# Attention's end in another order: the early tile's rows turned behind the last y, w2 asked for last, scatters released sooner, and tile 1's first steps and two small DVE tasks moved

**Trace summary.** One profiled execution on the slowest core, in us unless ns is written; L12 is line 12 of the kernel. 1 busy time (PEld: TensorE's weight loads), 2 busy tenths in 40 slices (PEclk: granted clock), 3 DMA queues, 4 the chain that ended last, 5 costly groups with the idle time before them and its releaser, 6 DMA issues.

```text
span 846.6 us, 15716 instructions
## 1 busy us (share of the span) xinstructions
PE 815.0 (96%) x5624; PEld 740.5 (87%) x5624; DVE 452.4 (53%) x715; ACT 379.8 (45%) x742; POOL 138.3 (16%) x170
## 2 busy tenths in 40 slices
PE   6999987989999999989999999999999999999997
PEld 6888866989999999988889888888888888888887
DVE  7989894868776666644444343343333334333332
ACT  5999973746665555544223312232232233223222
POOL 4003042178660000010001100100020010001001
PEclk9999996999999999999999999999999999999999
DMA  9988874879878987622001000200100000000000
GB/s 184 201 161 210 178 232 145 289 272 353 290 226 254 317 297 245 217 58 94 0 1 57 19 2 1 74 0 0 37 37 0 0 37 0 0 0 37 0 0 37
DMA packets 44121, 96.59 MB, mean 114 GB/s; under 512 B 9200, under 2 KB 25072, under 8 KB 43952
## 3 DMA queue, kind: packets, MB, share of 16 engines
q1 hardware_dynamic: 39984, 85.81, 34.7%
q0 software_dynamic: 3840, 9.47, 3.1%
q10 hardware_dynamic: 256, 0.79, 0.4%
HBM read 76.75 MB, written 19.29 MB: 113 GB/s over the span
## 4 chain that ended last, share of the span: by engine, by line
PE 79%; issue 1%; DMA 1%; DVE 1%; POOL 0%; SPq 0%; ACT 0%; DVEq 0%; ACTq 0%
PE h_ps L1852 16%; PE h_ps L1853 16%; PE h_ps L1851 16%; PE ym_ps L1851 7%; PE ym_ps L1853 7%; PE ym_ps L1852 7%; PE xTm_ps L1851 3%; PE xTm_ps L1853 3%; PE xTm_ps L1852 3%; PE xT_ps L1868 1%; PE xTm_ps L1859 1%; DMA w_raw<-in_w 1%; POOL out L1533 0%; DMA x_regions<-zero_row 0%; DVE w_lo L1729 0%
## 5 line engine op out<-in xcount | busy, mean ns | idle before, releaser
L1826 DVE TENSOR_TENSOR gs<-h_ps,sig 128x512 f32<-128x512 f32 x72 | 49.8, 692 | 176.5 <-ACT sig L1640 176.5
L1640 ACT ACTIVATE sig<-h_ps 128x512 f32<-128x512 f32 x72 | 43.1, 598 | 159.7 <-PE h_ps L1853 159.7
L1651 ACT CAST h_hi<-hid 128x512 fp32r<-128x512 f32 x72 | 44.6, 620 | 150.2 <-DVE hid L1829 150.2
L1851 PE MATMUL h_ps<-x_hi,w_hi 128*128 128x256 f32 x312 | 89.7, 288 | 6.6 <-DVEq L1753 3.4
L1852 PE MATMUL h_ps<-x_hi,w_lo 128*128 128x256 f32 x312 | 89.3, 286 | 0.0
L1853 PE MATMUL h_ps<-x_lo,w_hi 128*128 128x256 f32 x312 | 89.3, 286 | 0.0
L1853 PE MATMUL h_ps<-w_lo,wg_hi 128*128 128x512 f32 x216 | 85.2, 394 | 0.0
L1852 PE MATMUL h_ps<-w_hi,wg_lo 128*128 128x512 f32 x216 | 85.0, 394 | 0.0
L1851 PE MATMUL h_ps<-w_hi,wg_hi 128*128 128x512 f32 x216 | 84.1, 389 | 0.0
L1853 PE MATMUL h_ps<-w_lo,wv_hi 128*128 128x512 f32 x216 | 84.1, 389 | 0.0
L1851 PE MATMUL h_ps<-w_hi,wv_hi 128*128 128x512 f32 x216 | 84.0, 389 | 0.0
(11 more groups left out here) (237 smaller groups left out, 1794.2 us busy)
## 6 DMA issues: line engine op xcount, KB each, us to landing
w_raw<-in_w SPq DMA_DIRECT2D x52, 384.0 KB, 5.1
w_in<-in_w SPq DMA_DIRECT2D x52, 384.0 KB, 5.4
qkf_in<-in_qkf SPq DMA_DIRECT2D x43, 288.0 KB, 5.0
y_sorted<-x_tiles SPq DMA_DIRECT2D x13, 384.0 KB, 3.3
v_in<-in_v SPq DMA_DIRECT2D x24, 192.0 KB, 5.3
x_regions<-zero_row SPq DMA_DIRECT2D x12, 384.0 KB, 3.1
x_tiles<-x_regions SPq DMA_DIRECT2D x12, 384.0 KB, 3.8
g_in<-in_wg SPq DMA_DIRECT2D x3, 768.0 KB, 7.2
```

What stands on the lines that cost most here:

```text
L1640: nc.scalar.activation(sig[:], g_ps, ACT.Sigmoid).then_inc(sig_done, 1)
L1651: nc.scalar.copy(h2_hi[:, fb % HELD], hid[:]).then_inc(h2_hi_done, 1)
L1826: nc.vector.tensor_tensor(gs[:], g_ps, sig[:], ALU.mult).then_inc(gs_done, 1)
L1851: nc.tensor.matmul(out, hi, rhs_hi, start=first, stop=False)
```

**Timings so far.**

| | us |
|---|---|
| median of 3 runs | 852.22 (852.12 to 854.04) |
| the profiled execution's own time | 848.39 |
| its span | 846.6 |
| PE / DVE / ACT / POOL busy in the span | 815.0 / 452.4 / 379.8 / 138.3 |

**Task.**

```python
# attention, per batch and head, D = 48
for t in range(S):
    state = f[t, :, None] * state + outer(k[t], v[t])      # f = sigmoid(f_logit)
    y[t] = q[t] @ state
# experts: N, D, E, F = 3072, 384, 8, 1024
logits = x @ w_gate + modality_bias[modality_id]; e = argmax(logits)
out[e's tokens] = softmax(logits)[e] * (relu(x @ w1[e]) @ w2[e])
# dense: D, F = 384, 1536
xn = x / rms(x) * rms_g
result = (silu(xn @ w_gate) * (xn @ w_val)) @ w_out
```

**Modification.** Five edits. The early tile's `turn`, `hi_x` and `lo_x` move from drain step 0 to drain step 1, and on TensorE behind the last tile's y and the flag sum. The early loads of w2 go all behind the load of the rows. Scatters wait for fewer later tiles. The splits of the early w1 move by a step. At step 1, tile 0's key copy (ACT) goes ahead of tile 2's logs, and on VectorE tile 2's clamp, which stood in step 0 ahead of tile 1's scaling, comes behind it with tile 0's mask, ahead of the running sum. In the experts' first tile `rows_of_tiles` and `gates_of_tokens` move from the end of its VectorE work into its middle.

```diff
-        KEPT_BY = {2: 10, 3: 10, 4: 11, 5: 12, 6: 13, 7: 14, 8: 15, 9: 16, 10: 18, 11: 18, 12: 19, 13: 19, 14: 20, 15: 20, 18: 22, 19: 22}
+        KEPT_BY = {2: 10, 3: 10, 4: 11, 5: 12, 6: 13, 7: 14, 8: 15, 9: 16, 10: 17, 11: 18, 12: 18, 13: 19, 14: 19, 15: 19}
@@ sync
-            sp.wait_ge(y_done, NT - 3)
-            first.load_w2(sp, e, w2, ahead_sems, range(0, 2))
             for b in range(B):
                 sp.wait_ge(scattered[b], 16 * (LATE // B))
             sp.wait_ge(scattered_late, 16 * B)
             first.load_rows(sp, e, x_regions, ahead_sems)
-            first.load_w2(sp, e, w2, ahead_sems, range(2, GR))
+            first.load_w2(sp, e, w2, ahead_sems)
@@ scalar, step
+                if at(c, 0) and b == 1:
+                    keys_kept(tile(c, b, 1))
                 if (t := tile(c, b, -1)) and not (at(c, 0) and b == 0):
                     neg_logs(*t)
...
-                if at(c, CH) and b == 0:
-                    first.hi_w1(nc, act, 2, ahead_sems)
-                    first.hi_x(nc, act, xT_ps, ahead_sems)
                 if at(c, CH) and b == 1:
                     kept(tile(c, b, 2))
-                    first.hi_w1(nc, act, 3, ahead_sems)
+                    first.hi_x(nc, act, xT_ps, ahead_sems)
...
-                if at(c, CH - 1) and b >= B - 2:
-                    first.hi_w1(nc, act, b - (B - 2), ahead_sems)
+                if at(c, CH - 1) and b == B - 1:
+                    first.hi_w1(nc, act, 0, ahead_sems)
+                if at(c, CH) and b == 0:
+                    first.hi_w1(nc, act, 1, ahead_sems)
+                    first.hi_w1(nc, act, 2, ahead_sems)
+                if at(c, CH) and b == 1:
+                    first.hi_w1(nc, act, 3, ahead_sems)
@@ vector, step
+                if at(c, 0) and b == 1:
+                    clamp(*tile(c, b, -1))
+                    hold(c, b)
                 if (t := tile(c, b, -1)) and not (at(c, 0) and b == 0):
                     sums(*t)
-                if at(c, 0) and b == 1:
-                    hold(c, b)
...
                 if at(c, CH) and b == 1:
-                    first.lo_w1(nc, dve, 2, ahead_sems)
                     ...
                     nc.vector.tensor_copy(flag[:], least[:])
+                    first.lo_x(nc, dve, xT_ps, ahead_sems)
...
-                if t := tile(c, b, -2):
+                if (t := tile(c, b, -2)) and not (at(c, 0) and b == 0):
...
-                if at(c, CH - 1) and b == B - 1:
-                    first.lo_w1(nc, dve, 0, ahead_sems)
+                if at(c, CH) and b == 1:
+                    first.lo_w1(nc, dve, 2, ahead_sems)
                 if at(c, CH) and b == 0:
                     ...
+                    first.lo_w1(nc, dve, 0, ahead_sems)
                     first.lo_w1(nc, dve, 1, ahead_sems)
-                    first.lo_x(nc, dve, xT_ps, ahead_sems)
@@ tensor, step
-                if at(c, CH) and b == 0:
-                    pe.wait_ge(ks_done, GROWN)
-                    first.turn(nc, pe, xT_ps, ident, ahead_sems)
                 if at(c, CH) and b == 1:
                     read(c, b, tile(c, b, 2))
                     ...
                     nc.tensor.matmul(flag_ps, rt.ones_r[:], small[:], start=True, stop=True).then_inc(flag_sum, 1)
+                    pe.wait_ge(ks_done, GROWN)
+                    first.turn(nc, pe, xT_ps, ident, ahead_sems)
@@ experts, vector, body
                 if place == "first":
                     lo_w2(0, 3)
+                    rows_of_tiles()
                     next_w1(0)
...
                 if place == "first":
+                    gates_of_tokens()
                     next_w1(1)
...
                 next_w2(3)
-                if place == "first":
-                    rows_of_tiles()
-                    gates_of_tokens()
```

More of the change, by code:

```diff
@@ L225, in load_w1, with load_w2 @@
             sp.dma_start(self.w1_in[:, g], w1[e][:, g * KD * G1:(g + 1) * KD * G1]).then_inc(s.w1_landed, 16)
-    def load_w2(self, sp, e, w2, s, parts=range(GR)):
-        for g in parts:
+    def load_w2(self, sp, e, w2, s):
+        for g in range(GR):
             sp.dma_start(self.w2_raw[:, g], w2[e][:, g * 2 * DM:(g + 1) * 2 * DM]).then_inc(s.w2_landed, 16)
@@ L581, in step @@
                     nc.scalar.activation(rise[:, s % 2], run[:, s % 2, :, 1:P + 1], ACT.Exp).then_inc(factors, 1)
+                if at(c, 0) and b == 1:
+                    keys_kept(tile(c, b, 1))
                 if (t := tile(c, b, -1)) and not (at(c, 0) and b == 0):
                     neg_logs(*t)
[L584 to L588, removed]
+                if (t := tile(c, b, 1)) and t[2] < GROWN and not (at(c, 0) and b == 1):
+                    keys_kept(t)
                 if (t := tile(c, b, 3)) and t[2] < GROWN:
@@ L618, in step, with keys_kept @@
                     kept(t)
-                if at(c, CH - 1) and b >= B - 2:
-                    first.hi_w1(nc, act, b - (B - 2), ahead_sems)
+                if at(c, CH - 1) and b == B - 1:
[5 more added lines that the diff above has]
+                    first.hi_w1(nc, act, 3, ahead_sems)
                 if at(c, CH) and b == 2:
                     act.wait_ge(ahead_sems.w2_landed, 16 * GR)
+            def keys_kept(t):
+                _, s, n = t
+                act.wait_ge(k_turned, n + 1)
+                wait_past(act, ds_done, n - 3)
+                nc.scalar.copy(ks[:, s], ks_ps[:, :, 0:ROWS]).then_inc(ks_done, 1)
             def kept(t):
@@ L663, in hold, with clamp @@
                                             sc_ps[:].rearrange("p a j t -> p (a j) t"), keep, ALU.mult).then_inc(masked, 1)
+            def clamp(c, b, n):
+                dve.wait_ge(qkf_landed[b], (c + 1) * 32)
+                f = qkf_in[:, b, 2]
+                nc.vector.tensor_scalar(f, f, LEAST_LOGIT, None, ALU.max).then_inc(clamped, 1)
             def step(c, b):
@@ L699, in step @@
                                             AX.X, ALU.add).then_inc(x_kept, 1)
-                if t := tile(c, b, -2):
-                    dve.wait_ge(qkf_landed[t[1]], (t[0] + 1) * 32)
-                    f = qkf_in[:, t[1], 2]
-                    nc.vector.tensor_scalar(f, f, LEAST_LOGIT, None, ALU.max).then_inc(clamped, 1)
+                if (t := tile(c, b, -2)) and not (at(c, 0) and b == 0):
+                    clamp(*t)
                 if b == B - 2 and c - 1 in BATCH_OF:
```

**Outcome.** Faster: a run takes 1.2% less time than it did.

| | before | after |
|---|---|---|
| median of the timed executions on that chip, us | 852.17 (4 runs, 850.54 to 854.04) | 841.64 (4 runs, 839.47 to 845.02) |
| ratio | | 0.9879 (95% interval 0.9841 to 0.9918) |
| the profiled execution's own time, us | 848.39 | 841.74 |
| its span, us | 846.6 | 840.0 |

The kernel is 10.3 us faster (0.0121 of 852.17; 7.0 to 13.5 by the interval). The two profiled executions differ by only 6.6 us, so one of the two is not typical. At the same mean granted clock, 0.988, these two executions are 6.6 us apart.

What follows compares the result with a forecast made beforehand. TensorE was taken to bound the kernel over the whole span (815 of 846.6 us busy), though not where the change acts. Terms 5.5 + 1 + 1.5 = 8 us, 7 kept, gave 845.2 us, between 841.5 and 849.5.

Steps and rivals of the forecast that it cites:

- the early rows: Attention's end, TensorE: rows turned only after the last y, so their 2.96 us wait is covered.
- the low clock: Attention's end: if the clock stays at 2.4 GHz, scores, logits and y of the last tiles lose another 2 us.
- ACT's later split of w1: Attention's end: ACT's split stands a step later, which frees tile 23 by about 1.1 us.
- the last logits: Attention's end: the last logits, at 140.66 us before, should come about 5.5 us sooner.
- w2 would be in by 134 us: Attention's end, DMA: w2 with rows and scatters, 2.75 MB at 300 GB/s from 125 us, in by about 134 us.
- the unlikely slower case: w2 lands last at 150 GB/s, at 143 us, experts' first tile longer at low clock: 855 us; slower by over 0.3%: 0.04.
- the scatters that the rows wait for: Attention's end: these scatters leave some 2 us sooner.
- The start: VectorE no longer waits 1.45 us before tile 1's scaling; tile 1 and running sums 1.5 to 2 us sooner, 1 kept.
- Rows and gates: Experts' second tile: TensorE idles 3.47 us while VectorE finishes them; 2.1 us of work moves into gaps, worth 1.5 us.
- The microsecond taken off the sum: Whole kernel: terms made 8 us, 7 kept, since something may be given back to DMA or the clock.

**Why the prediction was right, and where it was short.**

The change was forecast to save 7 us, to 845.2 us; it saved 10.3 us (0.9879, 0.9841 to 0.9918), to 841.64. The direction and the places were right, the sizes were short.

**The main cause by the traces: attention's end is shorter, by 4.9 us between the two profiled executions and by 6.4 us between the means of five and three traces, for the most part because TensorE no longer stands for the early rows ahead of the last tiles' y.** Measured from the start of tile 8's scatter to ACT's first copy after the engines met, it took 35.6 to 38.7 us in five traces with the old end, that of the kernel before included (mean 37.1), and 30.62, 30.73 and 30.80 us in three traces with the turn at its new place. In all five the granted clock was 0.50 from 128 to 134 us, in all three it was 1.00. With the turn alone put back into the changed kernel it took 34.44 us: a wait of 3.00 us for the rows came back, and so did the low clock (sixteen y matmuls 1.95 us for 1.08). That one edit carries 3.7 us of this part in its trace; the time of the whole kernel doesn't separate it from noise (843.61 us for 841.64, ratios of 0.9898 and 0.9879 with intervals that overlap).

The forecast let ACT's later split of w1 free tile 23 by 1.1 us. It was not tried by itself, but tile 23's scores waited 0.37 to 2.62 us (mean 1.6) in the five traces with the old end and 0 to 0.68 us (mean 0.3) in the four with the later split, so this fits.

With the four edits of the end alone (turn, w2, scatters, w1 splits) the kernel took 847.12 us for 851.43 (0.9952, 0.9933 to 0.9970), 4.1 us less (2.6 to 5.7). With the rest of the change and the old end it was 4.6 us less (2.6 to 6.6). So in time the end is not shown to be more than half of the gain; that it is the larger part is read from the traces alone.

**The step that was short: what ends attention.** The forecast counted until the last logits and had them 5.5 us sooner. They came 7.05 us sooner, but the experts' first matmul only 5.6 us. In the kernel before, the last logits were out 2.4 us before ACT's first copy for the experts; after the change they are out 3.9 us before it, and the last scatter, which landed at 135.2 us, stands 2.5 us before it, as it does in all three traces with the new end. So the last scatter's landing now sets the end, which the forecast did not ask about. It had asked whether w2 would be in by 134 us, and that was right: the last of w2 landed at 133.3 us, at 321 GB/s from 127 to 134 us, and the congestion at 150 GB/s of the unlikely slower case did not come. With half of w2 asked for early again, attention's end took 30.80 us for 30.73.

**Order of w2 and the rows.** The forecast had the scatters that the rows wait for leave some 2 us sooner. Counted from tile 8's scatter the last of them left 1.1 us sooner and the rows were asked for 2.2 us sooner (17.2 us for 19.4), and nearly all of it came by w2's place: with half of w2 ahead again, that scatter took 5.1 us to land for 3.2, and the rows were asked for at 19.1 us. With the turn late enough this costs nothing (0.15 us of wait).

**The start: forecast 1 us, measured 1.6 by traces and 2.9 (1.0 to 4.7) by the time of that edit alone.** Tile 8's scatter began at 107.6, 110.9 and 107.0 us in three traces with the old order (mean 108.5) and at 105.7, 106.5, 106.9, 108.6 and 106.6 us in five with the new one (mean 106.9). What was short was to price it from one trace: in another execution of the same order VectorE's wait for tile 2's load was 2.30 us instead of 1.45, TensorE's gap before tile 1's keys 2.23 us instead of 1.37, the clock fell to 0.50 from 16 to 22 us, and the start took 3.3 us longer. The new order isn't free of this either: in the trace of the kernel after the clock was 0.50 from 22 to 24 us. With the old order and the gap filled with matmuls whose result is not used, the kernel took 850.51 us for 852.67 (0.9985, 0.9965 to 1.0006), so the clock as cause of the start's gain is seen in traces, not shown by time.

**Rows and gates: forecast 1.5 us; about 2.0 by traces.** The part from ACT's first copy to the end of the span took 703.4, 704.1, 704.8 and 703.7 us with the old place (mean 704.0), 702.3, 701.0, 702.3, 700.0 and 704.4 us with the new one (mean 702.0). What the forecast missed is what the earlier rows release: GpSimd waited 5.6 us for them instead of 17.8, and its wg_lo (the split of the dense layer's weights) starts at 162.48 us for 178.29, and beside it VectorE's four w_lo took 5.77 us for about 3.65. So TensorE's wait before the second tile's ym matmul fell only from 3.47 to 2.55 us in the kernel after; in return a later one of 1.64 us, behind a w_lo that had taken 3.96 us beside wg_lo, was gone. With this edit alone the kernel took 847.71 us for 852.67, by the ratio 5.8 us less (3.5 to 8.2). Its own trace does not account for that: it shows 1.7 us in this part, and 2.0 us in the two parts ahead, where nothing was changed. Together with the start it gave 4.6 us (2.6 to 6.6). How the time divides between these two is not settled closer than that.

**The microsecond taken off the sum.** The terms made 8 us and 7 were kept, for fear that something would be given back to DMA or the clock. Something was given back: of the 7.05 us of the last logits 1.4 did not arrive, as the last scatter took over. What outweighed it were the end and rows and gates, which by the traces were larger than their terms, and perhaps the clock. In 35 executions of the kernel before, on two chips, the mean granted clock was 0.9830, in four of the kernel after 0.9883. With two levels of 1.00 and 0.50 that is 2 x 0.0170 x 852 = 29.0 us at the lower level against 2 x 0.0117 x 842 = 19.7 us. As a busy TensorE loses at most half of such time, up to 4.6 of the 10.3 us came with the clock, as an estimate; it overlaps with the terms of the parts, and whether the change or the chip made the difference isn't shown. It fits that the two profiled executions, both at 0.988, are only 6.6 us apart: the one that the forecast started from was, at 848.39 us, faster than any of the 35 (849.22 us at 0.988 to 857.91 at 0.975).

By traces the three parts add up to 1.6 + 6.4 + 2.0 = 10.0 us, close to the 10.3 that were measured. These are means of three to five traces of different kernels each, so that the sum comes so close is in part luck.

**What to carry to other kernels.**

A wait on TensorE costs its own length and, where the clock then falls, it can cost as much again in the matmuls behind it (with the turn put back 3.00 us of wait and about 2.9 us in the matmuls up to the last y): put work that waits for a transfer behind all the work that doesn't, and price both. When what ended last comes sooner, ask what ends last then: here the last logits gave way to the last scatter's landing. Compare stretches over several executions before taking a small term from one trace, and look at the granted clock of each. When work on one engine is made earlier, follow whom it releases: here it let GpSimd run into VectorE.

**What was unexpected of the hardware.**

In 23 executions of one and the same kernel, the one before, on one chip the mean granted clock ranged from 0.975 to 0.987 and the time from 857.91 to 849.50 us, nearly in step. Part of the difference can arise in the first 20 us: a gap of 1.37 us on TensorE left the clock at 1.00, one of 2.23 us in another execution was followed by 6 us at 0.50. The Trainium skill's TensorE: Matmul & The Clock Gate, Part 1, says that the point at which the clock changes varies between runs of one kernel, as the hardware's observation isn't tied to the kernel's start. By that rule a gap may hit or miss, and the traces agree: in two kernels with the same new start order (after, and after with the turn put back) the clock fell near 20 us behind waits of 1.42 and 1.43 us, in the three others it stayed at 1.00 up to 28 us, behind waits of 0.88, 1.15 and 1.61 us. The longest of the five waits did not lower it, so the length of a gap alone does not decide.

VectorE's w_lo of 128x768 took 0.95 us alone and up to 3.96 us beside GpSimd's wg_lo in the kernel before (up to 5.12 us in the one with rows and gates alone), and nothing in the rows of waits tells of it; it shows only in its duration.
